# Tile 0's first two groups as fp32 products, tile 1's convolution summed by transposes, and a reordered start

## The edit

Tile 0's groups 0 and 1 become plain fp32 products of the weight as it was loaded (`wi_raw`) and an fp32 copy of the transposed convolution (`xt_raw`), two per chunk, into the two halves of `hps`. The weight comes in pieces of 5, 3, 3 and 5 chunks instead of four of 4, and the low part of the first piece is made after group 3's numerator. Tile 1's seven products are added by transposes, as tile 0's are, and GpSimd's four adding DMAs for them go. Tile 0's group 0 gets its denominator by ScalarE and the adding DMA, and group 1's beta moves from VectorE to GpSimd. GpSimd does all 13 convolution steps of tile 2 within tile 0 (before: 9, and 4 in tile 1). Tile 0's taps are the first load of the SyncE queue, x of tile 1 comes ahead of the second weight piece, and x of tile 2 ahead of the second weight `w_out`. TensorE does 36 products of 128 x 128 identities ahead of the first transposes.

```diff
+WARMUPS = 36
+    PIECE_GROUPS = ((0, 1), (2,), (3,), (4, 5))
...
# loads (SyncE)
+            load_taps(0, 0)
             load_x(0, 0)
             load_wi(0)
+            load_x(1, 1)
             load_wi(1)
-            load_x(1, 1)
             load_wi(2)
-            load_wi(3)
             sp.wait_ge(pre_sub, 1)
             load_taps(2, 0)
+            load_wi(3)
+            sp.wait_ge(first_conv, FIRST_CONV_STEPS)
+            load_x(2, 0)
             sp.wait_ge(pre_sub, 2)
             load_taps(3, 1)
             sp.dma_start(wo[:, :, :], w_out.rearrange("(c p) d -> p c d", p=P)).then_inc(wo_loaded, 16)
-            sp.wait_ge(first_conv, FIRST_CONV_STEPS)
-            load_x(2, 0)
...
# GpSimd
-            pool.wait_ge(first_conv, FIRST_CONV_STEPS)
             pool.wait_ge(pre_taps, 2)
             pool.wait_ge(x_loaded[1], after_dmas(1, 1))
-            for k in range(TAPS):
+            for k in range(TAPS - 1):
                 second_product_of(k)
-                if k == 5:
-                    second_half()
...
-            FIRST_STEPS_OF = (range(0), range(0, 2), range(2, 4), range(4, 6), range(6, 9), range(9, 9))
-            SECOND_REST = range(9, CONV_STEPS)
+            FIRST_STEPS_OF = (range(0), range(0, 4), range(4, 8), range(8, 11), range(11, 13), range(0))
...
                 for q in range(GROUPS):
-                    if first and q == 2:
-                        second_pairs()
-                    if first and q == 3:
-                        second_end()
                     group(t, odd, q, first)
+                    if first and q == 0:
+                        second_product_of(TAPS - 1)
...
# ScalarE, ahead of tile 0
+            wi_hi_piece(0)
+            act.wait_ge(xt_ps0, 1)
+            act.activation(xt_raw[0], ops[:, 0, :], ACT.Copy).then_inc(xt_raw_ready, 1)
+            act.wait_ge(xt_ps1, 1)
+            act.activation(xt_raw[1], ops[0:D1, 1, :], ACT.Copy).then_inc(xt_raw_ready, 1)
+            hi_part0(0, 0, ops[:, 0, :])
+            hi_part1(0, 0, ops[:, 1, :])
...
# VectorE, in tile 0
+                    if first and q == 2:
+                        lo_part0(1, ops[:, 0, :], 3)
+                        lo_part1(1, ops[:, 1, :], 4)
...
-                    if beta_on_dve(t, q):
-                        dve.wait_ge(abs_ready, q + 1)
-                        dve.tensor_scalar(slot(beta, g), slot(den, g), absb[:, 1:2], absb[:, 0:1],
-                                          ALU.mult, ALU.add).then_inc(first_beta, 1)
-                        dve.wait_ge(first_beta, q + 1)
-                        dve.tensor_tensor(slot(den, g), slot(den, g), slot(beta, g),
-                                          ALU.mult).then_inc(q_by_dve if q else first_q, 1)
-                        if q == 0:
-                            wi_lo_piece(3, 3 * PIECE, FF)
-                            pre_softmax_end(2, 0)
-                    elif q not in POOL_GROUPS + DMA_GROUPS:
+                    if first and q == 0:
+                        wi_lo_piece(2)
+                    if q not in POOL_GROUPS + DMA_GROUPS:
                         wait_beta(dve, t, q)
                         dve.tensor_tensor(slot(den, g), slot(den, g), slot(beta, g), ALU.mult).then_inc(q_by_dve, 1)
+                    if first and q == 3:
+                        dve.wait_ge(h_ready, 2)
+                        wi_lo_piece(0)
...
# TensorE
+            def raw_product(q):
+                for n in range(GROUP_CHUNKS[q]):
+                    units = slice((GROUP_START[q] + n) * P, (GROUP_START[q] + n + 1) * P)
+                    to = hps[:, 3 * q + n, :]
+                    if q == 0 and n == 0:
+                        pe.wait_ge(wi_loaded[0], 16)
+                        pe.wait_ge(xt_raw_ready, 1)
+                    pe.matmul(to, wi_raw(0)[:, 0, units], xt_raw[0], start=True, stop=False)
+                    if q == 0 and n == 0:
+                        pe.wait_ge(xt_raw_ready, 2)
+                    last = pe.matmul(to, wi_raw(0)[0:D1, 1, units], xt_raw[1], start=False, stop=True)
+                last.then_inc(h_ready, 1)
...
             def first_tile():
-                first_group()
-                for q in range(1, GROUPS):
-                    if q >= 2:
-                        pe.wait_ge(h_used, q - 1)
+                raw_product(0)
+                raw_product(1)
+                pe.wait_ge(xt_lo_ready, 2)
+                adding_transposes(second_prod, second_products)
+                for q in range(2, GROUPS):
+                    pe.wait_ge(h_used, q - 1)
                     first_product(q, 0, True)
-                    if q == GROUPS - 1:
-                        pe.wait_ge(xt_lo_ready, 3)
-                        transpose0(second_prod[0], hps[:, BANK0, :])
                     if q == LAG:
+                        pe.wait_ge(xt_lo_ready, 4)
                         pe.wait_ge(wo_loaded, 16)
                     if q >= LAG:
                         back(0, 0, q, True)
-                    if q == GROUPS - 2:
-                        pe.wait_ge(second_sum, 16)
-                        transpose1(second_prod[0], hps[:, BANK0, :])
+                pe.wait_ge(wi_lo_ready, PIECES)
...
             pe.wait_ge(ident_ready, 2)
-            first_transposes()
+            for n in range(WARMUPS):
+                pe.matmul(hps[:, 0, 0:P], ident[:, :], ident[:, :], start=True, stop=True)
+            adding_transposes(first_prod, first_conv)
             first_tile()
```

More of the change, by code:

```diff
@@ L68, in conv_rational_ffn @@
     PIECES = 4
-    PIECE = FF // PIECES
+    PIECE_GROUPS = ((0, 1), (2,), (3,), (4, 5))
+    PIECE_UNITS = [slice(GROUP_START[n[0]] * P, (GROUP_START[n[-1]] + GROUP_CHUNKS[n[-1]]) * P) for n in PIECE_GROUPS]
     assert sum(GROUP_CHUNKS) == CHUNKS and D1 == 64 and COLS == 512
@@ L105, in conv_rational_ffn, with wi_raw @@
         gate = sb("gate", [P, GATE_RING, GW])
-        wi_stage = gate[:, :, :].rearrange("p r w -> p (r w)")[:, 0:2 * FF].rearrange("p (n f) -> p n f", n=2)
+        RAW_AT = ((2, 0), (0, 0), (0, 6 * P), (1, 0))
+        def wi_raw(piece):
+            ring_slot, at = RAW_AT[piece]
+            width = 2 * (PIECE_UNITS[piece].stop - PIECE_UNITS[piece].start)
+            return gate[:, ring_slot, at:at + width].rearrange("p (n f) -> p n f", n=2)
+        xt_raw = [prod[0][:, 0:COLS], prod[1][0:D1, 0:COLS]]
         num_row = num[:, :, :].rearrange("p r w -> p (r w)")
@@ L178, in conv_rational_ffn @@
         second_products = sem("second_products")
[L179 to L183, removed]
+        xt_raw_ready = sem("xt_raw_ready")
         xt_ps0 = sem("xt_ps0")
@@ L223, in by_dma @@
         def by_dma(t, q):
-            if isinstance(t, int) and (t, q) in ((0, 0), (TILES - 1, GROUPS - 1)):
+            if isinstance(t, int) and (t, q) == (TILES - 1, GROUPS - 1):
                 return False
             return q in DMA_GROUPS
-        def beta_on_dve(t, q):
-            return isinstance(t, int) and t == 0 and q < 2
-        BETAS_ON_DVE = 1
         def wait_q(engine, t, q):
@@ L239, in wait_q @@
                 return
-            if isinstance(t, int) and t == 0 and q == 0:
-                engine.wait_ge(first_q, 1)
-                return
             if q in DMA_GROUPS:
-                engine.wait_ge(q_by_dma[DMA_GROUPS.index(q)], 16 * t + (16 if q else 0))
+                engine.wait_ge(q_by_dma[DMA_GROUPS.index(q)], 16 * t + 16)
                 return
@@ L254, in wait_beta @@
             per_tile = GROUPS - len(DMA_GROUPS)
-            engine.wait_ge(beta_by_pool, per_tile * t + sum(n not in DMA_GROUPS for n in range(q + 1)) - BETAS_ON_DVE)
+            engine.wait_ge(beta_by_pool, per_tile * t + sum(n not in DMA_GROUPS for n in range(q + 1)))
         EVACUATE_AT = LAG - 1
@@ L266, in load_wi @@
             def load_wi(piece):
-                units = slice(piece * PIECE, (piece + 1) * PIECE)
-                sp.dma_start(wi_stage[:, :, units], w_in[:, :, units]).then_inc(wi_loaded[piece], 16)
+                units = PIECE_UNITS[piece]
+                sp.dma_start(wi_raw(piece), w_in[:, :, units]).then_inc(wi_loaded[piece], 16)
             def load_x(s, parity):
@@ L387, in group @@
                     g = place(odd, q)
-                    pool.wait_ge(square_ready, len(DMA_GROUPS) * t + n)
+                    pool.wait_ge(square_ready, len(DMA_GROUPS) * t + n + 1)
                     pool.sem_inc(pool_passed, 1)
                     pool.dma_start(slot(den, g), slot(beta, g), accum_op=ALU.add).then_inc(q_by_dma[n], 16)
-                    return
-                if beta_on_dve(t, q):
                     return
@@ L401, in group, with tile @@
                 if isinstance(t, int) and t == TILES - 1 and q == GROUPS - 1:
-                    pool.wait_ge(beta_by_pool, (GROUPS - len(DMA_GROUPS)) * TILES + 1 - BETAS_ON_DVE)
+                    pool.wait_ge(beta_by_pool, (GROUPS - len(DMA_GROUPS)) * TILES + 1)
```

(88 more changed lines are left out.)

## The program it belongs to

```python
w = exp(weight_gen - max(weight_gen, axis=-1)); w = w / (sum(w, axis=-1) + 1e-9)   # 7 taps, 8 heads
x = einsum('bshk,bskhg->bshg', w, windows_of_7_tokens(x))                          # 4 x 4096 tokens, width 192
h = x.reshape(16384, 192) @ w_in                                                   # w_in 192 x 2048
P = a[0] + a[1]*h + a[2]*h**2 + a[3]*h**3
Q = 1 + abs(b[0])*abs(h) + abs(b[1])*h**2
out = (P / (Q + 1e-6)) @ w_out                                                     # w_out 2048 x 192
```

## Baseline

| what | before |
|---|---|
| time, median of 3 (lowest to highest) | 1341.12 us (1340.8 to 1341.74) |
| the profiled execution's own time | 1348.01 us |
| its span | 1346.2 us |
| TensorE busy | 1311.2 us (97%) |
| ScalarE busy | 1260.8 us (94%) |
| VectorE busy | 1190.0 us (88%) |
| GpSimd busy | 1057.5 us (79%) |
| chain that ended last, TensorE's share | 90% |

### One profiled run, no edit

The page is one execution under the profiler, slowest core; times in us unless marked ns, Lnnn a source line. Parts: engine busy times, 40 slices in busy tenths (PEclk is TensorE's granted clock), DMA queues, the critical chain, the costliest instruction groups (busy, mean ns, idle before and its releaser), DMA issues.

```text
span 1346.2 us, 19146 instructions
## 1 busy us (share of the span) xinstructions
PE 1311.2 (97%) x6960; PEld 1187.6 (88%) x6960; DVE 1190.0 (88%) x828; ACT 1260.8 (94%) x1033; POOL 1057.5 (79%) x656
## 2 busy tenths in 40 slices
PE   5789999999999999999999999999999999999998
PEld 4688999999999999999999999999999999999998
DVE  7978998988998988998988998988998988998876
ACT  3669999999999999999999999999999999999997
POOL 4677888888888888888888888888888888888422
PEclk9889999999999999999999999999999999999999
DMA  7636446446446446446446446446446446445333
GB/s 226 138 77 139 87 113 138 104 110 138 92 108 138 106 107 138 94 106 138 108 106 138 95 105 138 111 103 138 99 101 138 112 102 138 100 93 105 82 71 71
DMA packets 37550, 153.02 MB, mean 114 GB/s; under 512 B 4000, under 2 KB 11936, under 8 KB 37536
## 3 DMA queue, kind: packets, MB, share of 16 engines
q0 software_dynamic: 20128, 101.46, 38.5%
q1 hardware_dynamic: 16832, 51.16, 11.3%
q10 hardware_dynamic: 576, 0.23, 0.1%
HBM read 38.80 MB, written 12.58 MB: 38 GB/s over the span
## 4 chain that ended last, share of the span: by engine, by line
PE 90%; DVE 4%; ACT 2%; issue 1%; DMA 1%; POOL 1%; POOLq 0%; ACTq 0%
PE ops L795 46%; PE hps L785 41%; PE hps L733 1%; PE hps L739 1%; DVE gate L660 1%; DVE num L680 1%; DMA den<-beta 1%; DVE wi_lo L618 1%; ACT num L550 1%; DVE num L683 0%; ACT den L544 0%; ACT beta L547 0%; DMA taps_raw<-in_weight_gen 0%; ACT den L507 0%; PE ops L748 0%
## 5 line engine op out<-in xcount | busy, mean ns | idle before, releaser
L795 PE MATMUL ops<-wo,gate 128*128 128x192 f32 x4072 | 696.9, 327 | 7.6 <-DVE gate L660 6.1
L795 PEld LDWEIGHTS ops<-wo,gate 128*128 128x128 f32 x4072 | 675.4, 191 | 25.1 <-issue 7.2
L680 DVE TENSOR_TENSOR num<-num,hps 128x1536 f32<-128x1536 f32 (+1 forms) x192 | 301.2, 1569 | 128.5 <-ACT num L550 128.4
L660 DVE SCALAR_TENSOR_TENSOR gate<-num,coef,den 128x1536 f32<-128x1536 f32 x191 | 399.1, 2090 | 2.3 <-PE ops L795 1.3
L346 POOL TENSOR_TENSOR conv<-conv,prod 128x768 f32<-128x768 f32 x180 | 382.6, 2126 | 13.9
L343 POOL TENSOR_TENSOR prod<-xwin,taps 128x768 f32<-128x768 f32 x180 | 324.1, 1800 | 2.7
L683 DVE SCALAR_TENSOR_TENSOR num<-num,coef,hps 128x1536 f32<-128x1536 f32 (+1 forms) x192 | 314.3, 1637 | 6.8
L550 ACT ACTIVATE num<-hps,coef 128x1536 f32<-128x1536 f32 x190 | 283.8, 1493 | 0.0
L507 ACT ACTIVATE den<-den 128x1536 f32<-128x1536 f32 x191 | 258.2, 1352 | 13.3 <-DVE den L690 8.4
L510 ACT ACTIVATE den<-den 128x1536 f32<-128x1536 f32 x191 | 257.6, 1349 | 5.1
L390 POOL DMA_DIRECT2D den<-beta x126 | 110.5, 877 | 182.7 <-ACT beta L547 163.8
(11 more groups left out here) (79 smaller groups left out, 778.2 us busy)
## 6 DMA issues: line engine op xcount, KB each, us to landing
den<-beta POOLq DMA_DIRECT2D x126, 768.0 KB, 5.8
xwin<-in_x_windows SPq DMA_DIRECT2D x32, 960.0 KB, 4.6
out<-out_sb SPq DMA_DIRECT2D x31, 384.0 KB, 5.8
taps_raw<-in_weight_gen SPq DMA_DIRECT2D x30, 112.0 KB, 5.5
gate<-in_w_in SPq DMA_DIRECT2D x4, 512.0 KB, 11.2
wo<-in_w_out SPq DMA_DIRECT2D x1, 1536.0 KB, 14.1
second_row<-second_row POOLq DMA_DIRECT2D x1, 1152.0 KB, 14.8
second_row<-second_row POOLq DMA_DIRECT2D x3, 384.0 KB, 5.2
```

The source lines that it names most:

```text
L660: dve.scalar_tensor_tensor(slot(gate, g), slot(num, g), coef[:, 0:1], slot(den, g), ALU.add, ALU.mult).then_inc(gate_ready, 1)
L680: dve.tensor_tensor(slot(num, g), slot(num, g), h_of(q), ALU.mult).then_inc(num2_ready, 1)
L795: last = pe.matmul(ops[:, j // 2, (j % 2) * D:(j % 2 + 1) * D], gate[:, g % GATE_RING, n * COLS + j * P:n * COLS + (j + 1) * P], wo[:, c, ...
```

## On the chip

Change in run time: -0.66%.

The changed kernel takes 1336.37 us (median of seven, 1334.99 to 1337.35); the kernel before, run beside it, 1346.11 us: ratio 0.9934, interval 0.9915 to 0.9952, so 6 to 11 us faster. Of the 61 timed executions of the kernel before that were run beside this and the later kernels, 23 lie near 1341 us, 17 near 1346.3 and 19 near 1347.8 (two lie between, at 1342.0 and 1343.2), so its medians move with how many of each a set holds; those of the changed kernel stay within 2.4 us. Against the lowest of these groups the gain is some 4.5 us, against the highest 11.5.

What follows compares the result with a forecast made beforehand. TensorE was taken as the bound from tile 1 on, so the start of tile 1's first product counts: 78 - 61 - 5 = 12 us gained, 1329 us, range 1321 to 1338.

Steps and rivals of the forecast that it cites:

- a gain of 12 us: Whole kernel: 78 us before, less 61 for tile 1's first product, less 5 lost early in tile 1.
- group 0's h: Tile 0, group 0: its h still appears at about 25 us, and group 1's at 28.5 us.
- the second numerator: Tile 0, second group: its numerator at about 37 us instead of 43, without the VectorE detour.
- the first gate: Tile 0: the first gate at 42 us instead of 53, without the VectorE detour.
- tile 1's start: TensorE: tile 1's first product near 61 us, against 78.32 us before.
- The early stall of 5 us: Early in tile 1: TensorE stalls some 5 us, as GpSimd's tile 2 convolution makes denominators of groups 3 and 4 late.
- the work taken off VectorE: Tile 0's first two groups: both betas and one product leave VectorE, bringing the second numerator and first gate earlier.
- the transposes only fill idle time: TensorE in tile 0: the transposes fill time in which it idles, adding little to the path.
- The stretched product: VectorE: a denominator product of 1024 columns took 4.97 us beside GpSimd's adding DMAs for tile 1, which the change removes.
- an fp32 product of 512 columns: TensorE, tile 0's first two groups: about 0.9 us each, the ten about 9 us.
- The way to slower: Low clock doubles small and fp32 products, GpSimd's denominators come late; tile 1 at 82 us, 1345 us; slower's chance 0.07.

## Afterwards

### Why the prediction was right or wrong

The main cause of the 9.7 us is tile 1's convolution, now summed by TensorE's transposes early in tile 0 instead of by four adding DMAs; second is GpSimd's schedule, which does all of tile 2's convolution within tile 0. Put into the kernel before alone, the sum by transposes took it from 1346.3 to 1341.1 us, and with the schedule added to 1337.6; the full change is at 1336.4. With the adding DMAs put back in the changed kernel it took 1344.2 us, 7.8 more, and with the old schedule put back 1338.4, 2.0 more.

Two limits stand beside these numbers. Executions of the kernel before near 1341 us are as short as those with the sum alone, so on that kernel the sum's 5.2 us come from the longer executions, which are gone. And part of the 7.8 us is a collision that the kernel before does not have: group 0's denominator is by then made with an adding DMA too, and behind the sum's it is taken up 5.0 us later.

With the adding DMAs, tile 1's transposed sum is made late in the order of three engines: TensorE waited 3.5 us for its low part and then ran 24 products, which take 4.06 us at the high level, in 6.45 us, at a granted clock of 0.57 from 71 to 78 us. With the DMAs put back, it waited 5.4 us again. The kernel before:

```profile
72.17 6.45 PE L795 MATMUL ops<-wo,gate 128*128 128x192 f32 x24
```

How much of the gain is the clock is not shown. From 20 to 40, 40 to 60 and 60 to 80 us the kernel before has granted clocks of 0.74, 0.83 and 0.83, the changed kernel 1.00 each time, and no run changed the clock without changing the waits.

**Direction and range: right.** 1336.4 lies in 1321 to 1338. The likeliest time, 1329, was 7.4 us low: a gain of 12 us, read from a trace of 1348.01 us, was taken off the median of 1341.12. Between the two profiled executions the gain was 11.6 us, and 1348 less 12 would have been 1336. The kernel before runs near 1341, 1346.3 or 1347.8 us, and the trace was one of the longest. That 12 came so near 11.6 is in part luck. Tile 1's first product was forecast 17 us earlier and came 14.4 earlier; 5 us of that were to be lost early in tile 1, and 2.8 were. The two misses cancel.

**The milestones: nearly right.** Forecast were group 0's h at 25 us, the second numerator at 37, the first gate at 42, tile 1's start at 61; the trace has 24.9, 36.7, 42.5 and 63.9. The early stall of 5 us is there: in tile 1 TensorE waits 1.1 and 2.3 us for gates, and the 24 products behind the second wait take 5.85 instead of 4.06 us, at a granted clock of 0.72 from 84 to 90 us. The longer wait is for group 5's gate, and not for one of groups 3 and 4, as forecast. But the kernel before loses time early in tile 1 too, a little later, and the forecast did not set that against the 5 us. Its waits from 100 us to the end, of which the changed kernel has only the one of 1.3 us:

```profile
PE ops L795 <- ACT out_sb L501: 1.5, 1, 1.5
PE ops L795 <- DVE gate L660: 1.3, 1, 1.3
PE hps L785 <- DVE num L683: 0.6, 1, 0.6
```

So the lead is 14.4 us at tile 1's start, 8.9 at its group 3 (89.71 against 98.56 us) and 11.6 at the end.

**The cause: wrong.** The prediction gave the gain to the work taken off VectorE, let the transposes only fill idle time, and counted the adding DMAs only as what stretches a VectorE product to 4.97 us. With both denominators made by VectorE again the first gate came 3.5 us and tile 1 6.0 us later, and the kernel took 1337.0 us, 0.6 more. TensorE's lead of 6.0 us is down to 0.4 at tile 1's group 3 (89.7 and 90.1 us), because GpSimd issues group 5's adding DMA at 67.1 us in one and 67.6 in the other, and only the kernel with the lead has to wait for what follows from it. The stretched product is a smaller part: with the sum by transposes alone in the kernel before it took 3.49 us and the first gate ended 2.7 us earlier, while tile 1 started 10.2 us earlier.

**Two parts that cost were not seen.** The small products hold TensorE until 11.84 us while VectorE's first product is ready at 7.83; without them the kernel took 1333.0 us, though its first transposes ran at half the pace. The fp32 products then start 1.25 us earlier, and in tile 1 the wait for group 5's gate is 1.15 instead of 2.27 us and the 24 products behind it take 4.17 instead of 5.85 us. With five reduced-precision products per chunk in the first two groups it took 1332.4 us. The size was off too: an fp32 product of 512 columns was put at 0.9 us and takes 1.05 us, ten 10.5 us, where twenty-five reduced-precision ones end 6.1 us after they begin. Plain fp32 could pay where the low part of the weight is what is waited for; here VectorE idled for 5.1 us before 19.3 us and had time for it. The Trainium skill (FP8 and Floating Point Precision, "TensorE Precision Notes") says that true fp32 goes through the array in four passes; the trace agrees roughly: 1.05 against 0.233 us per product is 4.5.

**The way to slower did not come.** The forecast risk was that the small and the fp32 products run at the low clock; the granted clock is 1.00 from 20 to 80 us, and the fp32 products kept one pace, 1.05 us. The Trainium skill (TensorE: Matmul & The Clock Gate, "What's actually happening") says that the clock drops when TensorE idles; what the kernel before shows fits: its 5 waits from 20 to 80 us, of 1.4 to 6.6 us, stand beside granted clocks of 0.74 to 0.83. In the changed kernel, with waits of at most 2.0 us in that stretch, it stays at 1.00; from 78 to 84 us TensorE is busy for only 3.9 us, and from 84 to 90 us the granted clock is 0.72. The longest wait alone does not decide it: without the small products the clock was 0.84 from 49 to 55 us, with no wait over 2.0 us from 20 us on.

The parts do not add: the small products and the fp32 products cost 3.4 and 4.0 us when each alone is taken out of the changed kernel, and were not taken out together. The last 1.2 us between the kernel before with sum and schedule and the changed kernel are not assigned.

### What to carry to other kernels

A lead on the engine that bounds the kernel counts only if the next tile's inputs come earlier too: follow the latest of them (here an adding DMA issued by a busy GpSimd) before adding up the gain. Take a forecast difference off the time of the execution whose trace was read, and look at the scatter of the old kernel first. In a change of several parts, ask of each what it delays: two of these cost 3 to 4 us each.

### What the runs showed of the hardware

- One and the same kernel ran near 1341, 1346.3 or 1347.8 us. The mean granted clock of the longest executions was 0.991 or 0.992 and that of the shortest 0.994 to 0.996; those near 1346.3 us had 0.991 to 0.995, so the mean clock does not tell them from the others. Two traces differ by 2.5 us at tile 1's start, with granted clocks of 0.83 and 0.91 from 60 to 80 us.
- Without small products ahead of them, TensorE's first transposes took 1.06 to 1.09 us for four from TensorE's start at 7.83 us until 13.0 us, and 0.60 us from 13.6 us on (in the kernel before from 9.98 until 15.1 us, and from 15.8 us on); behind the small products they took 0.60 us from the first. The profile's granted clock is 1.00 in all three stretches. Having the faster pace sooner was not worth the place in the queue: 3.4 us.
- An fp32 product with 64 rows of weight takes as long as one with 128: their starts are 1.05 us apart at 512 columns in either case.
- An adding DMA of 768 KB takes 5.8 us from issue to landing at the median; group 5's of tile 0 took 10.9 us from issue (67.14 us) to use (78.06 us), in a stretch where x of a later tile was loading (960 KB, issued at 67.38 us). That the load is what slowed it was not tested.
